# Expert slots in two lanes, and the last output group finished tile by tile

**Profiler page.** The page is one execution under the profiler, slowest core; times in us unless marked ns, Lnnn a source line. Parts: engine busy times, 40 slices in busy tenths (PEclk is TensorE's granted clock), DMA queues, the critical chain, the costliest instruction groups (busy, mean ns, idle before and its releaser), DMA issues. The chain is left out here.

```text
span 1137.4 us, 25340 instructions
## 1 busy us (share of the span) xinstructions
PE 1066.1 (94%) x10332; PEld 828.4 (73%) x10332; DVE 673.9 (59%) x1381; ACT 586.3 (52%) x1229; POOL 322.8 (28%) x292
## 2 busy tenths in 40 slices
PE   3799999999999879999999999979999999999998
PEld 1577888888887779999999999835555555555554
DVE  5688888888888626665557556634443434343333
ACT  2577677777776644455656566523333333333332
POOL 5466767777766622200003000041010100000000
PEclk9899999999999969999999999979999999999999
DMA  7122123333231059999989871031010100000000
GB/s 115 22 43 46 35 39 71 86 79 70 67 85 51 9 194 397 391 388 392 394 293 376 293 261 37 23 93 30 29 29 2 49 8 29 1 29 1 28 1 28
DMA packets 130563, 131.19 MB, mean 115 GB/s; under 512 B 78280, under 2 KB 116880, under 8 KB 130448
## 3 DMA queue, kind: packets, MB, share of 16 engines
q1 hardware_dynamic: 120448, 105.72, 29.6%
q0 software_dynamic: 5536, 17.50, 4.5%
q10 hardware_dynamic: 4464, 6.35, 1.5%
HBM read 129.90 MB, written 21.68 MB: 133 GB/s over the span
## 5 line engine op out<-in xcount | busy, mean ns | idle before, releaser
L1736 PE MATMUL mlp_ps<-xg_t,win 128*128 128x512 f16 x864 | 201.8, 381 | 1.0 <-DVE xg_t L1816 1.0
L1747 PE MATMUL mlp_ps<-wout,sq_hl 128*128 128x384 f16 x1152 | 200.9, 326 | 0.0
L1356 PE MATMUL expert_ps<-xs_t,w_sb 128*128 128x128 f32 x1488 | 173.7, 277 | 4.7 <-issue 4.1
L1356 PEld LDWEIGHTS expert_ps<-xs_t,w_sb 128*128 128x128 f32 x1488 | 171.9, 194 | 7.1 <-issue 6.0
L1747 PEld LDWEIGHTS mlp_ps<-wout,sq_hl 128*128 128x128 f16 x1152 | 112.7, 98 | 83.4
L1736 PEld LDWEIGHTS mlp_ps<-xg_t,win 128*128 128x128 f16 x864 | 84.9, 98 | 93.7 <-issue 1.9
L1823 DVE TENSOR_TENSOR sq<-relu 128x512 f32<-128x512 f32 x96 | 66.5, 692 | 138.0 <-ACT relu L1773 136.7
L1467 DVE TENSOR_TENSOR w_hl<-w_sb,w_hl 128x1536 fp32r<-128x1536 f32 x62 | 108.6, 1753 | 54.4 <-ACT w_hl L1402 54.3
L1367 PE MATMUL expert_ps<-w_hl,ht_hl 128*128 128x384 f32 x744 | 137.4, 339 | 0.6 <-issue 0.6
L831 DVE TENSOR_TENSOR p_cur<-newt,cst 128x256 f16<-128x256 f32 x288 | 108.8, 419 | 46.6 <-PE newt L445 43.1
L1773 ACT ACTIVATE relu<-mlp_ps 128x512 f32<-128x512 f32 x96 | 57.3, 597 | 146.6 <-PE mlp_ps L1736 145.1
(11 more groups left out here) (222 smaller groups left out, 1638.4 us busy)
## 6 DMA issues: line engine op xcount, KB each, us to landing
w_sb<-in_moe_w SPq DMA_DIRECT2D x62, 1536.0 KB
sorted_y<-ys ACTq DMA_DIRECT2D x31, 200.0 KB
xs<-sorted_x SPq DMA_DIRECT2D x31, 192.0 KB
k_raw<-in_k SPq DMA_DIRECT2D x24, 192.0 KB, 3.0
q_pad<-in_q SPq DMA_DIRECT2D x24, 192.0 KB, 3.8
v_raw<-in_v SPq DMA_DIRECT2D x24, 192.0 KB, 4.0
out<-o_sb SPq DMA_DIRECT2D x6, 768.0 KB, 3.5
sorted_x<-zeros SPq DMA_DIRECT2D x11, 384.0 KB, 4.1
```

What stands on the lines that cost most here:

```text
L1356: mm = pe.matmul(ps[:, 1 + half, c * P:(c + 1) * P], w1_sb[j % 2][:, kd, f], xs_t[:, kd], start=(kd == 0), stop=(kd == KD - 1))
L1736: mm = pe.matmul(ps[:, 4 + f % 2, :], win[:, a, kd, f * P:(f + 1) * P], xg_t[:, par, b, kd], start=(kd == 0 and a + b == 0), stop=(kd == K ...
L1747: mm = pe.matmul(ps[:, t, 0:DM], sq_hl[:, f % RING, a, t * P:(t + 1) * P], wout[:, b, f], start=(f == 0 and a + b == 0), stop=(f == K2 - 1 ...
```

**Old kernel.**

| what | value |
|---|---|
| time, median of 3 runs | 1139.73 us (1139.12 to 1146.21) |
| profiled execution, its own time | 1139.16 us |
| its span in the profile | 1137.4 us |
| TensorE (matmul) busy | 1066.1 us, 94% |
| VectorE busy | 673.9 us, 59% |
| ScalarE busy | 586.3 us, 52% |
| expert up product, L1356 | 1488 matmuls, 173.7 us |
| expert down product, L1367 | 744 matmuls, 137.4 us |
| MLP up and down, L1736 and L1747 | 201.8 and 200.9 us |
| moved by DMA | 131.19 MB, of it 105.72 MB on queue q1 |

**Reference program.**

```python
# 1. delta-rule attention, per head, token after token (B=4, H=8, S=768, D=48)
y[:, :, t] = einsum('bhd,bhde->bhe', q[:, :, t], state)
state = state + bt * einsum('bhd,bhe->bhde', kt, vt - einsum('bhde,bhd->bhe', state, kt))
# 2. top-1 mixture of experts on x (3072, 384): 8 experts, w1 (384, 1024), w2 (1024, 384)
expert_idx = argmax(logits, axis=1)
for e in range(E):
    mask = expert_idx == e
    out[mask] = gate_w[mask, None] * (maximum(x[mask] @ w1[e], 0) @ w2[e])
# 3. dense MLP on the result: w_in (384, 2048), w_out (2048, 384)
h = maximum(x @ w_in, 0)
return (h * h) @ w_out
```

**Patch.** Slots still use buffer j % 2 and the same flag, but slot j of each part now takes tile `tile(j)` of that part's sorted list: even places go through its first half, odd places through its second half. The result row is stored where the tile, not the slot, stands. In the last MLP group the down products of blocks 14 and 15 are run for tiles 0 and 1, then tile 2, then tile 3, and each tile is scaled and stored by itself (tiles 0 and 2 by ScalarE, 1 and 3 by VectorE).

```diff
+        Consts.ORDER = self.ORDER = [self.tile(j) for j in range(self.NS)]
+    def tile(self, j):
+        if j < self.NS1:
+            return j // 2 + j % 2 * ((self.NS1 + 1) // 2)
+        return (j - self.NS1) // 2 + (j - self.NS1) % 2 * ((self.NS2 + 1) // 2)
...
-    a[:, cs.SLOT:cs.SLOT + cs.NS] = np.arange(cs.NS)
+    a[:, cs.SLOT:cs.SLOT + cs.NS] = cs.ORDER
...
+    def row(j):
+        return (sh.ORDER[j] + (NS1 if j >= NS1 else 0)) * P
...
-            act.dma_start(sorted_y[j * P:(j + 1) * P, :], ys[:, j % 2]).then_inc(s_store[j % 2], 16)
+            act.dma_start(sorted_y[row(j):row(j) + P, :], ys[:, j % 2]).then_inc(s_store[j % 2], 16)
...
-        slot = cst[:, cs.SLOT:cs.SLOT + NS2]
+        slot = cst[:, cs.SLOT + NS1:cs.SLOT + NS]
...
+        def store_last():
+            for t in range(GT):
+                sp.wait_ge(s_last[t], 1)
+                row = t * (NT // GT) * P + (NC - 1) * P
+                sp.dma_start(out[row:row + P, :], o_sb[:, t]).then_inc(s_out, 16)
+
         def store(g, _):
+            if not another(g):
+                store_last()
+                return
...
-                if f >= LAG:
+                if f >= LAG and (another(g) or f < K2):
                     mlp_down(g, f - LAG)
...
+        def last_down():
+            for ts in ((0, 1), (2,), (3,)):
+                for f in range(K2 - LAG, K2):
+                    pe.wait_ge(s_sq_lo, K2 * (NC - 1) + f + 1)
+                    for t in ts:
+                        for a, b in PARTS:
+                            mm = pe.matmul(ps[:, t, 0:DM], sq_hl[:, f % RING, a, t * P:(t + 1) * P], wout[:, b, f],
+                                           start=False, stop=(f == K2 - 1 and a == 1))
+                        if f == K2 - 1:
+                            mm.then_inc(s_last_ps, 1)
...
+            if not another(g):
+                for t in range(0, GT, 2):
+                    act.wait_ge(s_last_ps, t + 1)
+                    act.activation(o_sb[:, t], ps[:, t, 0:DM], ACT.Copy, scale=o_scale[:, par, t:t + 1])\
+                       .then_inc(s_last[t], 1)
+                return
...
+            if not another(g):
+                for t in range(1, GT, 2):
+                    dve.wait_ge(s_last_ps, t + 1)
+                    dve.tensor_scalar(o_sb[:, t], ps[:, t, 0:DM], o_scale[:, par, t:t + 1], None, ALU.mult)\
+                       .then_inc(s_last[t], 1)
+                return
```

More of the change, by code:

```diff
@@ L52, in __init__ @@
         self.YROW = self.DM + 16
+    def tile(self, j):
+        if j < self.NS1:
+            return j // 2 + j % 2 * ((self.NS1 + 1) // 2)
+        return (j - self.NS1) // 2 + (j - self.NS1) % 2 * ((self.NS2 + 1) // 2)
 class Consts:
+    ORDER = []
     def __init__(self, NT, E):
@@ L1664, in mlp @@
     s_out = sem("s_out")
+    s_last_ps = sem("s_last_ps")
+    s_last = [sem(f"s_last_{t}") for t in range(GT)]
     def each_group(body):
@@ L1688, in _ @@
         each_group(store)
-        sp.wait_ge(s_out, 16 * NC)
+        sp.wait_ge(s_out, 16 * (NC - 1 + GT))
     @block.gpsimd
@@ L1758, in group @@
                     mlp_turn(g + 1, f - 4)
+        def last_down():
[8 more added lines that the diff above has]
+                            mm.then_inc(s_last_ps, 1)
         first_turn()
         each_group(group)
+        last_down()
     @block.scalar
@@ L1786, in group @@
                     turned(g + 1, 1 - par, f - 4)
-            act.wait_ge(s_m2, K2 * g + K2)
+            if another(g):
+                act.wait_ge(s_m2, K2 * g + K2)
             wait(act, s_out, 16 * g)
             act.wait_ge(s_o_scale, g + 1)
+            if not another(g):
[4 more added lines that the diff above has]
+                return
             for t in range(2):
@@ L1834, in group @@
                     turned(g + 1, 1 - par, f - 4)
-            dve.wait_ge(s_m2, K2 * g + K2)
+            if another(g):
+                dve.wait_ge(s_m2, K2 * g + K2)
             wait(dve, s_out, 16 * g)
             dve.wait_ge(s_o_scale, g + 1)
+            if not another(g):
[4 more added lines that the diff above has]
+                return
             for t in range(2, GT):
```

**Forecast.** TensorE was taken to bound the kernel, so that only its waits could be removed: 1139.7 us less 4.2 in the expert stage and 2.0 at the end gives 1133.5 us, expected between 1131.0 and 1136.8.

**Effect.** The kernel now needs 0.67% less time.

| what | before | after |
|---|---|---|
| median of 9 runs, us | 1144.14 | 1133.45 |
| lowest to highest, us | 1138.71 to 1146.21 | 1131.79 to 1138.22 |
| profiled execution: time, span, us | 1139.16, 1137.4 | 1133.42, 1131.6 |
| moved on queue q1, MB | 105.72 | 80.56 |

The ratio of after to before is 0.9933, 95% interval 0.9913 to 0.9953: faster by 0.7%. On 1139.7 us that is 7.6 us (5.4 to 9.9); the two profiled spans differ by 5.8 us. The medians alone are a poor measure here: that of the kernel before was 1139.73 us in three runs, 1144.14 in these nine, and 1141.13 in the 24 that were made beside the first four experiments.

What follows compares the result with a forecast made beforehand.

Steps and rivals of the forecast that it cites:

- DMA traffic does not slow the matmuls, only its waits can be regained: Expert stage: TensorE does the same 78 or 79 matmuls per window at 387 or 40 GB/s, so only waits can go.
- Six to eight loads fewer, 4.2 us of the 4.7 us of waits: Expert stage: some six to eight weight loads fewer, regaining 4.2 of 4.7 us that TensorE waited.
- The end gives 0.6 + 1.4 = 2.0 us: After the last matmul: one scaling instead of two, 0.6 us, and a last store of 192 KB instead of 768, 1.4 us.
- The new order of the last down products waits for almost nothing: Last MLP group: the last split is ready at 1129.12 us, about when six matmuls of block 14 are done, 1129.24.
- The way to the slower side: Expert-stage waits are VectorE's splits and stay; at the end four stores and interleaved order cost 1 us more: 1141 us.

Runs made afterwards that it cites:

- the first four experiments: Against the kernel before: new tile order alone, 0.9953; end alone, 0.9977; changed kernel with old weight loads, 0.9964; changed kernel with one end store, 1139.43 us.

**Why the prediction was right.**

The main cause of the outcome is that the lanes need eight weight loads fewer. TensorE had waited 4.7 us in the expert stage, and all but 0.6 us of it went with the loads (0.2 us was left without any): they were waits for weights. From slot 1 to slot 30 the stage took 293.20, 292.71 and 292.27 us in three profiles with 24 slots that load, 288.57, 287.74 and 287.71 us in three with 16, and 287.73 us with no load at all after slot 1. The means of the first two groups differ by 4.7 us. The 292.27 us are those of the lanes with the weights loaded at the old 24 slots. Most of the gain lies at two slots, 3.6 us with the restarts, where the loads of w_out came on top of the weights: with the old loads, but w_out, which the MLP needs, loaded only in small part, these two waits were gone.

- "DMA traffic does not slow the matmuls, only its waits can be regained": held. An undisturbed slot takes 9.88 us at full and at low traffic. The 25 MB taken off, 19% of all that the kernel moves, are worth 0.4% of its time for that reason.
- "Six to eight loads fewer, 4.2 us of the 4.7 us of waits": eight loads, and 4.63 us in the pair of profiles. Read as waits it was off in both directions, and that the two nearly cancel is luck. Only 3.5 us of listed waits went: the 0.6 us before a down product stayed, as it does with all loads left out, so it was never a wait for weights, and one of 0.6 us before an up product was left. But what went took 1.1 us more with it than the view of waits had counted.
- "The end gives 0.6 + 1.4 = 2.0 us": it gave 2.3 us, 5.2 to 2.9 us from the last matmul to the end of the span. With one large store put back it was 4.6 us, so the store's size was worth 1.7 us (1.4 estimated) and the scaling 0.6. The median landing of an output store was 3.5 us for 768 KB and is 1.9 us for 192 KB. The Trainium skill, "DMA: Bandwidth & Descriptors", section "Anatomy of one DMA", gives a fixed cost of about 2.0 us plus the bytes over 436 GB/s for the GpSimd path, which makes, as an estimate, 3.8 and 2.5 us for these two sizes; the traces here, of stores issued from SyncE, lie below both.
- "The new order of the last down products waits for almost nothing": held. The 24 reordered matmuls took 4.11 us. The 12 of one block take 2.11, with 0.17 in which the next may already start, so two blocks in a row need 4.05.
- The way to the slower side, waits that belong to VectorE's work and four stores that cost more than one, came about only for the 0.6 us before a down product, which follow a scaling that VectorE did late. The other waits followed the loads: without any load they were all but gone (0.2 us left), though VectorE was busy as long as before (673.6 us for 673.9). Each small store's issue took 0.34 us and, but for the last, lay under TensorE's work.

The sum of the causes is 4.6 + 2.3 = 6.9 us, the prediction had 6.2, and the measured ratio stands for 7.6 us (5.4 to 9.9). That the median of 1133.45 us falls on the forecast of 1133.5 is luck in part: the forecast started from 1139.7 us, and the nine runs of the kernel before that were made beside it had a median of 1144.14. The profiled spans differ by less, 5.8 us, and the rest is accounted for in the traces. The stage began 0.33 us earlier after the change; the time from slot 0 to slot 1, in which TensorE comes back from its lower clock (granted 0.51 from 421 to 426 us before, 1.00 behind it), was 12.09 us before and 12.80 after; the first 27 matmuls of the MLP took 7.63 and 8.32. That is 0.33 - 0.71 + 4.63 - 0.69 + 2.27 = 5.8 us. The two losses are no part of the change: over the eight profiled kernels these two stretches ran from 12.09 to 13.03 and from 7.47 to 8.90 us, and did not follow the loads. The timelines of the MLP's first block, kernel after and then the kernel with only the end changed:

```profile
745.94 8.32 PE L1758 MATMUL mlp_ps<-xg_t,win 128*128 128x512 f16 x27 [0.98 <-DVE xg_t L1857]
```

```profile
752.78 7.47 PE L1758 MATMUL mlp_ps<-xg_t,win 128*128 128x512 f16 x27 [0.98 <-DVE xg_t L1857]
```

The code is the same; the wait ahead of it is the same too.

**What to carry to other kernels.**

When a queue is full but the bottleneck engine is busy, count what the engine waits, not the bytes: 25 MB fewer were worth 4.7 us here, and with all the rest of the loads gone too the stage was at most 0.8 us shorter (287.73 us, for 287.71 to 288.57 with the lanes). Look for the place where a second burst of loads comes on top: most of the gain was there. With double buffers that alternate, order the work so that the items of one buffer, not neighbouring items, share what is loaded. At the end of a kernel, cut the last output so that only a small piece is scaled and stored behind the last matmul: that gave 2.3 us, 1.7 of them from the four stores in place of one.

**What the runs showed of the hardware that was not expected.**

**The largest spread lies in front of everything that was edited.** The eight profiled kernels share their attention stage, yet the up product of slot 0 began at 421.72, 421.39, 423.95, 424.26, 420.06, 425.93, 426.13 and 422.27 us, 6.1 us apart, nearly as much as the whole change brings. From 0 to 100 us TensorE did 990 matmuls in the kernel before and 1018, 952 and 973 in those that began the stage at 420.06, 424.26 and 425.93 us; in this stage it does 16 a microsecond, so that is up to 2.4 us later, and not by its clock (granted 0.95 before, 1.00 in the last two). The two latest lost some 3 us more near the end of the attention stage (274 and 275 matmuls from 380 to 400 us, for 324). Windows of the kernel before, then of the changed kernel with one store at the end:

```profile
395.00:400.00 5.00, 4.42 (x97) 4.09 (x93) 2.07 (x5) 3.59 (x11) 2.18 (x3) 1.00 0.12 43
```

```profile
395.00:400.00 5.00, 4.26 (x52) 3.90 (x49) 1.83 (x5) 3.08 (x8) 0.86 (x1) 0.50 0.00 0
```

The granted clock of 0.50 is the lower level (1.2 GHz for 2.4), and TensorE had been at work before it fell, at 1.00 and busy for 4.42 us of the 5 from 385 us on. Such differences are probably why the medians of nine runs (1144.14 and 1133.45 us) lie further apart than the causes add up to, and why pairs of slots in one trace tell more than times do. What makes an execution take one course or the other was not found.

**A wait of 2 us in the expert stage can cost nearly twice that.** In the kernel before with only 16 columns loaded of every part of w_out, TensorE had been busy without a gap (5.00 of 5 us in each window from 535 to 550 us); after 2.08 us of waiting the granted clock was 0.68 in the window of 555 to 560 us, that is, partly the lower level, and the 48 matmuls behind it took 7.23 us for 5.52. The two slots lost 3.9 us together. The waits of 1.5 to 1.8 us before slots 20 and 21 did not do this: the clock stayed 1.00 and the next 48 matmuls took 5.60 us. The Trainium skill, "TensorE: Matmul & The Clock Gate", section "Part 1: The HAM clock gate", says that idleness gates TensorE's clock to half and that the point of the change varies from run to run; the two levels and the spread of 7.47 to 8.90 us for the same first 27 MLP matmuls agree with it in kind.

**DMA traffic near 390 GB/s left TensorE's pace alone.** With the DMA engines full (387 GB/s, 500 to 510 us before) and nearly idle (40 GB/s, 700 to 710 us) a slot took 9.88 us either way. The Trainium skill, "DMA: Bandwidth & Descriptors", section "Bandwidth", puts the limit between HBM and the core at about 358 GB/s when both cores of a memory domain stream and lists up to 425 GB/s for one core alone; with one core running, the 363 to 398 GB/s in the windows shown here in which the engines were full lie between the two.
